# Softmax-sum guard and reciprocal moved ahead of the sum of y on VectorE, in a fused attention and two-MLP kernel

**Trace summary.** How to read it: one execution, slowest core, us unless ns; L and a number is a source line. 1 busy time by engine, 2 the same in 40 slices (tenths; PEclk the granted TensorE clock), 3 DMA queues, 4 the chain that set the end, 5 groups by cost and what they waited for, 6 DMA issues and landing times.

```text
span 843.5 us, 12783 instructions
## 1 busy us (share of the span) xinstructions
PE 818.1 (97%) x4966; PEld 734.9 (87%) x4966; DVE 410.2 (49%) x629; ACT 248.2 (29%) x465; POOL 183.9 (22%) x202
## 2 busy tenths in 40 slices
PE   7789999999999999999999999999999999999998
PEld 6669989899998998988988888888888888888887
DVE  6877787787787778734232213223122222322222
ACT  2423333334343333334222212222121222212212
POOL 4755445364453545410000000000000000000000
PEclk9779999999999999999999999999999999999999
DMA  9622423424243252330110101011010101001001
GB/s 250 174 69 79 143 81 103 124 76 136 86 112 109 78 150 72 116 131 7 57 38 1 38 0 38 1 38 37 1 37 0 37 0 37 0 0 38 1 1 37
DMA packets 34241, 53.49 MB, mean 63 GB/s; under 512 B 3456, under 2 KB 26112, under 8 KB 34208
## 3 DMA queue, kind: packets, MB, share of 16 engines
q1 hardware_dynamic: 34208, 53.04, 21.3%
HBM read 43.59 MB, written 9.44 MB: 63 GB/s over the span
## 4 chain that ended last, share of the span: by engine, by line
PE 72%; issue 9%; POOL 8%; DMA 5%; DVE 4%; SPq 1%; ACT 0%; POOLq 0%; DVEq 0%; ACTq 0%
PE out_ps L859 6%; PE out_ps L857 6%; PE gate_ps L858 6%; PE gate_ps L859 6%; PE out_ps L858 6%; PE gate_ps L857 6%; PE val_ps L857 6%; PE val_ps L859 6%; PE val_ps L858 6%; DMA rk_sb<-in_rkw 4%; PE h_ps L857 2%; PE h_ps L858 2%; PE h_ps L859 2%; PE y_ps L939 2%; PE lnt_ps L864 2%
## 5 line engine op out<-in xcount | busy, mean ns | idle before, releaser
L815 DVE TENSOR_TENSOR prod<-gate,val_ps 128x512 f32<-128x512 f32 x71 | 48.8, 688 | 258.4 <-ACT gate L600 258.4
L600 ACT ACTIVATE gate<-gate_ps 128x512 f32<-128x512 f32 x71 | 42.4, 597 | 278.0 <-PE val_ps L859 277.9
L859 PE MATMUL out_ps<-wo_hi,prod_lo 128*128 128x384 f32 x288 | 97.1, 337 | 0.0
L857 PE MATMUL out_ps<-wo_hi,prod_hi 128*128 128x384 f32 x288 | 97.0, 337 | 0.0
L858 PE MATMUL out_ps<-wo_lo,prod_hi 128*128 128x384 f32 x288 | 96.7, 336 | 0.0
L859 PE MATMUL gate_ps<-y_hi,gv_lo 128*128 128x512 f32 (+1 forms) x219 | 86.0, 393 | 0.0
L858 PE MATMUL gate_ps<-y_lo,gv_hi 128*128 128x512 f32 (+1 forms) x219 | 85.8, 392 | 0.0
L857 PE MATMUL val_ps<-y_hi,gv_hi 128*128 128x512 f32 (+1 forms) x219 | 84.7, 387 | 0.0
L859 PE MATMUL val_ps<-y_hi,gv_lo 128*128 128x512 f32 (+1 forms) x219 | 84.6, 386 | 0.0
L857 PE MATMUL gate_ps<-y_hi,gv_hi 128*128 128x512 f32 (+1 forms) x219 | 84.6, 386 | 0.0
L858 PE MATMUL val_ps<-y_lo,gv_hi 128*128 128x512 f32 (+1 forms) x219 | 84.6, 386 | 0.0
(11 more groups left out here) (109 smaller groups left out, 1691.3 us busy)
## 6 DMA issues: line engine op xcount, KB each, us to landing
vrk_sb<-in_vrk SPq DMA_DIRECT2D x24, 576.0 KB, 5.5
rk_sb<-in_rkw SPq DMA_DIRECT2D x48, 192.0 KB, 3.5
wq_sb<-in_rkw SPq DMA_DIRECT2D x48, 96.0 KB, 2.3
y_scratch<-yt_sb SPq DMA_DIRECT2D x36, 128.0 KB, 4.0
y_raw<-y_scratch SPq DMA_DIRECT2D x6, 768.0 KB, 4.4
gv_raw<-in_w_gate_val SPq DMA_DIRECT2D x20, 192.0 KB, 5.4
out<-out_sb SPq DMA_DIRECT2D x5, 768.0 KB, 3.5
wo_raw<-in_w_out SPq DMA_DIRECT2D x1, 2304.0 KB, 10.1
```

What stands on the lines that cost most here:

```text
L600: nc.scalar.activation(gate[:, i, :], gate_ps[i][:, :], ACT.Sigmoid).then_inc(gate_ready, 1)
L815: nc.vector.tensor_tensor(prod[:, i, :], gate[:, i, :], val_ps[i][:, :], ALU.mult).then_inc(prod_ready, 1)
L857: nc.tensor.matmul(out_ap, hi, w_hi, start=first, stop=False)
L859: return nc.tensor.matmul(out_ap, lo, w_hi, start=False, stop=last)
```

**Old kernel.**

| | us |
|---|---|
| median of 3 runs | 844.48 |
| lowest, highest | 842.91, 844.77 |
| the profiled execution's own time | 845.23 |
| its span in the trace | 843.5 |
| TensorE busy | 818.1 (97%) |
| VectorE busy | 410.2 (49%) |
| ScalarE busy | 248.2 (29%) |
| GpSimd busy | 183.9 (22%) |

**Reference program.**

```python
# attention, for each token t:   y_t = r_t (state + u*k_t v_t^T);  state = w_t*state + k_t v_t^T
h    = x @ w_in                                   # 3072x384 by 384x1024
e    = exp(h - max(h))
sm   = e / (sum(e) + 1e-9)                        # the guard (+1e-9) and the reciprocal
solu = h * sm
ln   = (solu - mean(solu)) / sqrt(var(solu) + 1e-6) * g_ln
z    = ln @ w_out                                 # 1024x384
out  = (sigmoid(z @ w_gate) * (z @ w_val)) @ w_out2      # 384x1536 twice, 1536x384
```

**Modification.** On VectorE, two calls in the step change places. `invert_sum(m)` (a wait for `exp_done`, the guard 128x1, a wait for it, the reciprocal 128x1) now comes before `keep_y(m)` (waits for `y_done` and `bonus_ready`, one sum of 128x384). The instructions themselves, their waits and the other engines' programs are as they were.

```diff
                 if live(m, 3):
                     lnt_lo_part(m, b, 1)
+                if live(m, 2):
+                    invert_sum(m)
                 if live(m, 1):
                     keep_y(m)
-                if live(m, 2):
-                    invert_sum(m)
                 if first:
```

**Forecast.** TensorE was taken to bound the first phase. Removed waits of 3.1 us less an early cost of 1.5 us gave 1.6 us less, 842.9 us, between 841.0 and 844.9 with 8 chances in 10.

**Effect.** New time over old: 0.9962, so close to no change.

| | us |
|---|---|
| before, median of 16 runs (lowest, highest) | 845.23 (842.91, 848.2) |
| after, median of 16 runs (lowest, highest) | 842.55 (840.11, 843.63) |
| ratio after to before, 95% interval | 0.9962 (0.9952 to 0.9972) |
| the profiled execution after, own time and span | 840.76 and 839.0 |

The ratio and its interval are the recorded comparison of the timed runs, and not the quotient of the two medians, which is 0.9968 (2.7 us) and lies inside the interval. By the ratio, 0.38% of 845.2 us is 3.2 us, with 2.4 to 4.1 us as its interval.

The account below looks back on a forecast made before the run.

Parts of the forecast that it names:

- The pair fits in the idle time and the sum of y stays where it was: VectorE, steady step: the 0.38 us pair fits the 1.23 us idle time; sum of y could start at 203.32 against 203.34.
- Mean, variance, rstd and normalise pass on the 0.38 us in full: After make_solu, steady step: these four come 0.38 us earlier, since their engines stand waiting.
- The gain, 3.1 us: TensorE's waits for normalised rows: eight of 0.34 us go (2.7 us), and 0.38 of a longer one near 329 us.
- The early cost, 1.5 us: Early steps, where the sum of y would wait behind the exponential's sum and the pair: 1.5 us lost in all.
- Step 4: Early step at 67.08: sum of y would start at 67.90, transpose of y at about 68.5 instead of 67.71: 0.7 us.
- Steps 2 and 3: The two steps before the one at 67.08: same order, about 0.4 us lost each, with make_solu late too.
- The way to the other side: Sum of y slips 0.1 us in some twenty steady steps; transposes of y pass on 2 us; ends at 846.4 us.

**Why the prediction was nearly right and half too small.**

**Main cause.** The kernel got 0.38% faster (medians 842.55 us against 845.23, recorded ratio 0.9962) because make_solu, the multiplication by the inverted sum, starts 0.38 us earlier on VectorE, and TensorE waits for what follows from it after every odd step (a step is one turn of VectorE's loop). Before, VectorE stood idle 1.23 us for the product y, then ran the sum of y, then the guard and the reciprocal (0.38 us together), then make_solu. Now the pair runs in the idle time. In the trace, ten odd steps (5 to 23) give 0.38 us each, 3.84 us. With the new order in the odd steps alone the kernel took 842.07 us (ratio 0.9958) and kept the whole gain; with it in the even steps alone it took 845.89 us (ratio 1.0016) and TensorE's eight waits of 3.2 us in all were as before; with the new order and a second, useless pair between the sum of y and make_solu the gain was undone (847.38 us, ratio 1.0038), and the waits came back, nine of 3.9 us in all. That run was slower than the undone gain and the early cost explain, and part of the excess is open.

**What was forecast, point by point.**

- The pair fits in the idle time and the sum of y stays where it was: right, and with more room than was worked out. The forecast put the release (0.04 us) and the pair (0.38 us) ahead of the sum of y and found 0.02 us to spare. But 0.38 us is what make_solu has to wait, since it needs the inverse; the sum of y doesn't, and where y was there first it started 0.27 us after the pair's start (66.87 to 67.14), 0.08 us after the reciprocal's. In the steps from 5 on it started 0.19 to 0.37 us after the reciprocal's start, so by this an estimated 0.11 to 0.29 us were to spare.
- Mean, variance, rstd and normalise pass on the 0.38 us in full: right. Normalise starts 4.17 instead of 4.55 us after the sum of y.
- The gain, 3.1 us as eight waits of 0.34 us and 0.38 of a ninth: right in kind, too small in size, measured 3.84. Two errors make it up. A wait of 0.34 us was taken as the most that each step can give, but that idle time is counted from the modelled end of the transposes before. From start to start the distance fell from 0.95 to 0.56 us, by the full amount. And the last odd step, 23, was left out, since it showed no wait: in that one profiled run TensorE's clock had fallen to half just there and the slow matmuls covered the wait. From the sum of y of step 23 to that of step 24 it took 13.40 us with the changed order, and 13.78 us where make_solu was held back again by the second pair, both without a dip.
- The early cost, 1.5 us: too large, measured about 0.9. Step 4 was put at 0.7 us and costs 0.70 to 0.71 in all three kernels that have the new order there (15.88 or 15.89 us against 15.18 or 15.19). That hit is in part luck: the forecast's own times, 68.5 for 67.71 us, differ by 0.79, and they hold the pair at 0.38 us where it held up the sum of y by 0.27. Steps 2 and 3 were put at 0.4 us each. Step 3 costs 0.22: from its find_max to the transposes of its normalised rows, for which TensorE waits 3.1 us, it took 8.91 us in the changed kernel and with the new order in the odd steps alone, and 8.69 us before and with it in the even steps alone. In step 2 no cost can be told. Make_solu starts 0.36 us later there with the new order, but normalise started 8.74 us after find_max in both kernels with half of the change, and 9.29 and 9.73 us after it before and after, so something else held it. The stretch of steps 2 and 3 as a whole lies anywhere between 32.57 and 34.20 us in the five profiles, with parts at a low granted clock.
- The sum: 3.84 less 0.92 is 2.9 us, where 1.6 was forecast; the timed runs give 3.2 (2.4 to 4.1). What failed is thus the size of both terms, by 0.7 and 0.6 us, each making the net gain too small. That the median of 842.55 us lies so near the 842.9 us forecast is luck: the forecast started from 844.48, the median of three runs, and the 16 runs of before came out at 845.23. By the forecast's own chances the outcome, faster by over 0.2%, had 0.42, a little less than no change within 0.2% (0.44).
- The way to the other side, a sum of y that slips by 0.1 us in each steady step, didn't happen. By the room in the first point, an estimate, it would have taken an exponential about 0.2 us later.

**What the even steps show.** There TensorE has two blocks of the first MLP's second product to do, and it reaches the normalised rows long after they are made: in one such step of the kernel before they were ready at 223.0 us and TensorE came to them at 225.55. The same 0.38 us is gained on VectorE in those steps and is worth nothing. In step 4, where the exponential ends after y, the order only costs.

The Trainium skill says, on its page Perfetto Trace Analysis, in "Optimization Strategies", that where the matmul engine idles for other engines, those that block the critical path are to be optimized. The traces agree, and sharpen it: of the 23 steps in which the two calls change places, ten gave the gain, and half of the change alone brought all of it.

The Trainium skill also says, on its page VectorE: DVE Perf Modes, in "The TRN2 errata", that the fixed term of a VectorE operation was measured as about 150 cycles, at a clock of 0.96 GHz; that makes an estimate of 0.16 us for an operation with one value a row. The traces agree for the guard, 0.14 to 0.15 us, and the reciprocal, 0.16 to 0.17 us; with their waits they put off make_solu by 0.38 us for two values a row.

**What to carry to other kernels.**

A pair of tiny dependent instructions between a wait and the long operation behind it costs its full time, here 0.38 us; put it on the other side of the wait, if its inputs are there in time. Check that for every kind of step, not for the steady one alone: here the inputs were in time in the steady steps, with 0.11 to 0.29 us to spare, and in steps 3 and 4 they were not, at 0.2 and 0.7 us. An operation that waits for nothing of the pair is held up by less than one that does (0.27 against 0.38 us). And where steps alternate, find the parity whose wait ends last, and change the order there only; that variant has a ratio of 0.9958 against 0.9962, a difference within the intervals, but its trace shows step 4 without the cost. Step 3, an odd one, still pays in it.

**What the runs showed of the hardware.**

TensorE's granted clock fell to half in the middle of a dense phase, in three of five profiled executions: from 353.3 to 356.7 us before (0.51), from 326.5 to 329.8 us with the new order in the even steps (0.52), and from 351.0 to 354.5 us with it in the odd steps (0.51). There was none after the change, and none with the second pair. In all three cases TensorE had no state product to do in that step and had just waited 0.65 us for the sum of y; of the four such waits in each execution, the others had no dip behind them. In the dip a matmul of 256 columns was started every 0.21 us instead of 0.12. The Trainium skill, on its page TensorE: Matmul & The Clock Gate, in "Part 1: The HAM clock gate", says that the number of slow matmuls at a kernel's start varies from run to run. The five traces agree: from 8 to 33 us the granted clock was 0.80 in three and 0.66 in two. With the new order in the odd steps the dip cost 1.06 us (14.46 us from the sum of y of step 23 to that of step 24, against 13.40), and it covered a wait that is 0.41 us in the changed kernel, which had no dip. In the profile before it took 0.64 us, since it covered a longer one, 0.79 us in the kernel with the second pair, which had no dip either; 0.64 us is a seventh of the 4.5 us between the two single profiles.
